# Attention with the keys' low part held once, GpSimd doubling the keys' high part, projections behind the scores, and a reordered opening

**Trace summary.** The page is one execution under the profiler, slowest core; times in us unless marked ns, Lnnn a source line. Parts: engine busy times, 40 slices in busy tenths (PEclk is TensorE's granted clock), DMA queues, the critical chain, the costliest instruction groups (busy, mean ns, idle before and its releaser), DMA issues.

```text
span 1329.5 us, 30682 instructions
## 1 busy us (share of the span) xinstructions
PE 1160.4 (87%) x11950; PEld 995.6 (75%) x11950; DVE 663.4 (50%) x1788; ACT 482.5 (36%) x1403; POOL 328.1 (25%) x552
## 2 busy tenths in 40 slices
PE   2169999999999999997768988999889998989998
PEld 0157777777777777776556787898878987879898
DVE  7676666666665554454564344543454423545211
ACT  4243344344434322223444333433343323434211
POOL 4248748359276272000350000000000000000000
PEclk9979999999999999998789989999899998999999
DMA  7564362463642522132131000001000010000000
GB/s 148 138 139 111 91 152 78 110 137 79 130 117 71 122 62 74 54 90 70 46 107 37 0 1 11 11 1 46 1 11 1 12 46 1 11 1 12 10 11 20
DMA packets 124928, 78.72 MB, mean 59 GB/s; under 512 B 92684, under 2 KB 117252, under 8 KB 124788
## 3 DMA queue, kind: packets, MB, share of 16 engines
q1 hardware_dynamic: 124788, 76.76, 23.2%
HBM read 62.58 MB, written 14.16 MB: 58 GB/s over the span
## 4 chain that ended last, share of the span: by engine, by line
PE 41%; DVE 6%; ACT 5%; issue 2%; DMA 0%; SPq 0%; ACTq 0%; DVEq 0%
PE bank L1021 21%; PE ybank L1021 10%; PE bank L1166 3%; ACT qks L1303 2%; DVE qks L1423 2%; PE bank L1151 2%; PE sbank L1140 2%; DVE mx L1458 1%; PE sbank L1141 1%; ACT probs L1316 1%; PE ybank L1242 1%; DVE h L1477 1%; ACT h L1323 1%; DVE on L1471 1%; PE bank L1179 0%
## 5 line engine op out<-in xcount | busy, mean ns | idle before, releaser
L1021 PE MATMUL bank<-us,wc 128*128 128x256 f32 x1152 | 161.2, 295 | 1.3 <-DVE h L1477 1.3
L1021 PEld LDWEIGHTS bank<-us,wc 128*128 128x128 f32 x1152 | 151.9, 200 | 3.6 <-DVE h L1477 2.0
L1021 PE MATMUL ybank<-wc,h 128*128 128x320 f32 x864 | 149.4, 321 | 0.0
L1477 DVE SCALAR_TENSOR_TENSOR h<-bank,h 128x512 fp32r<-128x512 f32 x72 | 49.8, 692 | 187.6 <-ACT h L1323 187.6
L1021 PEld LDWEIGHTS ybank<-wc,h 128*128 128x128 f32 x864 | 133.0, 195 | 0.2
L1316 ACT ACTIVATE probs<-sbank,nm 128x128 f32<-128x128 f32 (+5 forms) x84 | 53.4, 635 | 163.6 <-DVE nm L1459 163.6
L725 DVE SCALAR_TENSOR_TENSOR stt<-cbank,total,bd 120x120 f32<-120x120 f32 (+1 forms) x198 | 67.0, 339 | 72.6 <-PE cbank L506 62.5
L506 PE MATMUL cbank<-stt,phi 120*120 120x120 f32 (+1 forms) x374 | 83.6, 305 | 9.1 <-DVE stt L725 2.4
L1423 DVE TENSOR_TENSOR qks<-bank,qks 64x384 fp32r<-64x384 f32 x96 | 53.3, 555 | 74.3 <-ACT qks L1303 73.5
L384 POOL TENSOR_TENSOR invs<-invs,outer 128x31 f32<-128x31 f32 (+15 forms) x155 | 86.1, 555 | 12.1
L347 POOL TENSOR_TENSOR amask<-pack,hm 120x384 f32<-120x384 f32 (+1 forms) x66 | 53.4, 811 | 132.2 <-PE rot L449 132.2
(11 more groups left out here) (152 smaller groups left out, 2617.2 us busy)
## 6 DMA issues: line engine op xcount, KB each, us to landing
pack<-in_em SPq DMA_DIRECT2D x17, 720.0 KB, 6.5
rmask<-in_rz SPq DMA_DIRECT2D x60, 180.0 KB, 2.7
pack<-in_em SPq DMA_DIRECT2D x60, 120.0 KB, 2.3
decay<-in_wz SPq DMA_DIRECT2D x17, 255.0 KB, 3.4
vtok<-in_vn SPq DMA_DIRECT2D x6, 640.0 KB, 4.6
probs<-x_scratch SPq DMA_DIRECT2D x4, 960.0 KB, 5.4
out<-yst SPq DMA_DIRECT2D x24, 160.0 KB, 1.9
x_scratch<-ystage SPq DMA_DIRECT2D x60, 60.0 KB, 1.6
```

Source lines behind the costliest of these rows:

```text
L1021: m = nc.tensor.matmul(o, l, rr, start=first and n == 0, stop=last and n == len(pairs) - 1)
L1477: v.scalar_tensor_tensor(h2[:, i % 3, 1, :, :], o, 0.0, f(h2[:, i % 3, 0, :, :]), ALU.max, ALU.subtract)\
```

**Old kernel.**

| what | value |
|---|---|
| time, median of 3 runs | 1334.28 us (1330.8 to 1336.75) |
| profiled execution, its own time | 1331.27 us |
| its span in the profile | 1329.5 us |
| TensorE busy in the span | 1160.4 us (87%) |
| DVE, ScalarE, GpSimd busy | 663.4, 482.5, 328.1 us |
| 0 to 40 us: TensorE busy; DMA busy share, rate | 6.90 us; 0.74, 152 GB/s |
| 40 to 80 us: TensorE busy, granted clock | 12.10 us, 0.77 |
| 100 to 600 us: TensorE busy, granted clock | 478.99 us, 1.00 |
| 640 to 1200 us: TensorE busy in four stages of 140 us | 110.89, 128.71, 127.55, 125.53 us |
| GpSimd busy after 780 us | 0 |

**Computes.**

```python
# 1. recurrence over 768 steps, 4 batches x 8 heads, state 40 x 40 per head
for t in range(S):
    y[:, :, t] = einsum('bhd,bhde->bhe', rt, state)
    Sa = einsum('bhde,bhe->bhd', state, at)
    state = state * wt[:, :, None, :] - einsum('bhd,bhe->bhde', Sa, bt) + einsum('bhd,bhe->bhde', vt, kt)
# 2. x = y as (4, 768, 320); 4 experts of causal attention, the best 2 gated by softmax
for e in range(E):
    q, k, v = x @ wq[e], x @ wk[e], x @ wv[e]              # head size 64
    a = softmax(where(causal, -1e9, scale * (q @ k.T)))
    out += gate_e * (a @ v @ wo[e])
# 3. token and channel mixing
u = x + (relu(x.T @ w_tok1) @ w_tok2).T
out = u + relu(u @ w_ch1) @ w_ch2                          # 320 -> 1536 -> 320
```

**Modification.** In the opening, the loads of `hm`, of the unit matrices, of values, tokens, masks, the fourth group of keys and the fourth of decays stand ahead of the first store. The unit matrices come from a contiguous 32 x 32 input. ScalarE masks unit k + 1 before it copies unit k out of PSUM. GpSimd prepares units 11 to 15 behind the mask of unit 0.
In the attention, the low part of the keys is written to one half of the partitions only, and its product takes 64 rows. For batches 1 to 3 GpSimd copies the keys' high part to the other half; in batch 0 ScalarE still does. DVE follows each ScalarE copy. The projections stand right behind the scores of their step on every engine, and three of them come in earlier steps.

```diff
@@ prep_units
-    late = {-LEAD + 10: (11, 16), 0: (16, 19), ...
+    late = {-3: (11, 16), 0: (16, 19), ...
@@ recurrence, sync
+            sp.dma_start(hm[:, :], hm_d).then_inc(hm_in, 16)
             load_decay(0)
             load_keys(0)
-            sp.dma_start(hm[:, :], hm_d).then_inc(hm_in, 16)
...
             def load_unit_matrices():
-                sp.dma_start(invs[:, :, :], id_d[0:C, 0:C].partition_broadcast(P)).then_inc(mats_in, 16)
+                sp.dma_start(invs[:, :, :], eye_d.partition_broadcast(P)).then_inc(mats_in, 16)
...
+            load_unit_matrices()
+            load_rmask(0)
+            load_values(0)
+            load_vtok(0)
+            load_keys(3)
+            load_rmask(1)
+            load_values(1)
+            load_values(2)
+            load_decay(3)
             for k in ticks:
-                if k == -LEAD + 8:
-                    load_unit_matrices()
...
-                        load_values(0)
-                        load_vtok(0)
-                        load_values(1)
-                        load_values(2)
@@ recurrence, gpsimd
-            pool.wait_ge(hm_in, 16)
...
+                    else:
+                        pool.wait_ge(hm_in, 16)
@@ recurrence, scalar
+            zero(carry[:, :, :].rearrange("p x e -> p (x e)"))
             for k in range(-LEAD - 1, NUNIT + 3):
...
+                if k < -1:
+                    for f in small_units(k + 1):
+                        mask_small(f)
                 for f in small_units(k):
...
-                for f in small_units(k + 1):
-                    ... (the masks, now mask_small)
+                if k >= -1:
+                    for f in small_units(k + 1):
+                        mask_small(f)
@@ mixers, qk_fills
-        at = {2: ("q", 0, 0), 3: ("k", 0, 0), ATT - 1: ("q", 0, 1), ATT + 1: ("k", 0, 1),
+        at = {1: ("q", 0, 0), 2: ("k", 0, 0), 3: ("k", 0, 1), ATT - 1: ("q", 0, 1),
@@ mixers, gpsimd
+            for s in dup_pos:
+                _, a, x, pair, h = s
+                hs = slice(h * HALF, (h + 1) * HALF)
+                for el in range(2):
+                    pool.wait_ge(qk_hi, 2 * qk_pos[s] + el + 1)
+                    m = nc.gpsimd.tensor_copy(kh[(1 - el) * HD:(2 - el) * HD, el, hs], f(kh[el * HD:(el + 1) * HD, el, hs]))
+                m.then_inc(doubled, 1)
@@ mixers, tensor, scores
+                    if a > 0:
+                        pe.wait_ge(doubled, dup_pos["qk", a, "k", pair, u // (NBLK // 2)] + 1)
...
-                    m = mm(o[:, k0:k1], q, kl[:, e % 2, k0:k1], start=False, stop=not diag)
+                    m = mm(o[:, k0:k1], q[0:HD, :], kl[0:HD, e % 2, k0:k1], start=False, stop=not diag)
@@ mixers, the order of a step (the same on tensor, scalar, vector)
                         scores(a, n + 1)
+                    if a < B:
+                        for x, pair, h in qk_fills(j):
+                            qk(a, x, pair, h)
                     if m >= 0:
...
-                        for x, pair, h in qk_fills(j):
-                            qk(a, x, pair, h)
@@ mixers, scalar, qk
-                    for top in range(1 if x == "q" else 2):
-                        m = cp(dst[top * HD:(top + 1) * HD, el, :], o[el * HD:(el + 1) * HD, 0:HALF], ACT.Copy)
-                m.then_inc(free_a, 1)
+                    to = own_half(x, el)
+                    m = cp(dst[to * HD:(to + 1) * HD, el, :], o[el * HD:(el + 1) * HD, 0:HALF], ACT.Copy)
+                    if x == "k" and a == 0:
+                        m = cp(dst[(1 - to) * HD:(2 - to) * HD, el, :], o[el * HD:(el + 1) * HD, 0:HALF], ACT.Copy)
+                    m.then_inc(qk_hi, 1)
@@ mixers, vector, qk
-                o = drain(("qk", a, x, pair, h))
...
-                    for to in ((1,) if x == "q" else (0, 1)):
-                        fr = 0 if x == "q" else to
-                        m = v.tensor_tensor(lo[...], o[...], f(hi[...]), ALU.subtract)
+                    fr = own_half(x, el)
+                    dve.wait_ge(qk_hi, 2 * qk_pos["qk", a, x, pair, h] + el + 1)
+                    m = v.tensor_tensor(lo[...], o[...], f(hi[...]), ALU.subtract)
```

More of the change, by code:

```diff
@@ L60, in prep_units @@
 def prep_units(k):
-    late = {-LEAD + 10: (11, 16), 0: (16, 19), 1: (19, 22), 2: (22, 25), 3: (25, 28)}
+    late = {-3: (11, 16), 0: (16, 19), 1: (19, 22), 2: (22, 25), 3: (25, 28)}
     if k in late:
@@ L83, in recurrence @@
 def recurrence(nc, sems, em1, em2, rz, wz, vn, consts, x_dram, tri_dram, inv_dram, wqkvg, shared):
-    cmask_d, bd_d, hm_d, id_d, ones_d = consts
+    cmask_d, bd_d, hm_d, id_d, ones_d, eye_d = consts
     ident, xin, wraw, x_in, wraw_in = shared
@@ L242, in load_tinv @@
                 else:
-                    sp.wait_ge(zeroed, 1)
+                    sp.wait_ge(zeroed, 2)
                 xs = slice(matrix(units[0]), min(matrix(units[-1]) + 3, B * H))
@@ L273, in store_inverses @@
                 load_tinv(u, 0)
+            load_unit_matrices()
[7 more added lines that the diff above has]
+            load_decay(3)
             for k in ticks:
                 y = k - 3
-                if k == -LEAD + 8:
-                    load_unit_matrices()
                 if k == INV0:
                     store_inverses(0)
-                if live(k + 2):
+                if k >= 0 and live(k + 2):
                     load_rmask(k + 2)
                 q, i = divmod(k + LEAD + 5, PER)
-                if i == 0 and PW <= q < NG:
+                if i == 0 and PW + 1 <= q < NG:
                     load_decay(q)
                 q, i = divmod(k + LEAD + 4, PER)
-                if i == 0 and 3 <= q < NG:
+                if i == 0 and 4 <= q < NG:
                     load_keys(q)
@@ L615, in zero, with mask_small @@
                 cp(t, hm[:, 0:1].to_broadcast(list(t.shape)), ACT.Copy, scale=0.0).then_inc(zeroed, 1)
+            def mask_small(f):
+                u, g = unit(f)
+                R, nh = RW[g], HEADS[g]
+                act.wait_ge(scaled, f + 1)
+                if f >= PF:
+                    act.wait_ge(full, pos["N", f - PF] + 1)
+                for j in range(nh):
+                    last = cp(amaskn[0:R, f % PF, j, :], pack1[0:R, f // PER % P1, f % PER, AVEC, :], ACT.Copy, scale=hm[0:R, j:j + 1])
+                last.then_inc(amn_ready, 1)
+            zero(carry[:, :, :].rearrange("p x e -> p (x e)"))
             for k in range(-LEAD - 1, NUNIT + 3):
@@ L657, in _ @@
                     cp(nwut[0:R, m_ % 2, :], got(("WT", m_))[0:R, 0:P], ACT.Copy).then_inc(free_a, 1)
-                for f in small_units(k + 1):
[L659 to L666, removed]
+                if k >= -1:
+                    for f in small_units(k + 1):
+                        mask_small(f)
                 if k == -LEAD + 12:
                     zero(tinv[:, :, :].rearrange("p x t -> p (x t)"))
-                    zero(carry[:, :, :].rearrange("p x e -> p (x e)"))
         @block.vector
@@ L893, in mixers @@
                 fills.append(("s", a, n + 1))
+            if a < B:
+                fills += [("qk", a, x, pair, h) for x, pair, h in qk_fills(j)]
             if m >= 0:
@@ L903, in mixers @@
                     fills.append(("ot", a, late_turn(n)))
-                fills += [("qk", a, x, pair, h) for x, pair, h in qk_fills(j)]
                 fills += [("v", a, w) for w in v_fills(j)]
@@ L931, in mixers @@
     r_pos = {s: n for n, s in enumerate(ring)}
+    qk_pos = {s: n for n, s in enumerate([s for s in fills if s[0] == "qk"])}
+    dup_pos = {s: n for n, s in enumerate([s for s in fills if s[0] == "qk" and s[2] == "k" and s[1] > 0])}
     with ExitStack() as ctx:
@@ L996, in mixers @@
         full, free_v, free_a = sem("full"), sem("mfree_v"), sem("mfree_a")
+        qk_hi, doubled = sem("qk_hi"), sem("doubled")
         maxed, expd = sem("maxed"), sem("expd")
@@ L1014, in staged, with own_half @@
             return wt[:, at:at + math.prod(WPARTS[n][0].shape[2:])]
+        def own_half(x, el):
+            return 0 if x == "q" else el
         def hi_lo(a, b):
@@ L1301, in qk @@
                 for el in range(2):
-                    for top in range(1 if x == "q" else 2):
-                        m = cp(dst[top * HD:(top + 1) * HD, el, :], o[el * HD:(el + 1) * HD, 0:HALF], ACT.Copy)
-                m.then_inc(free_a, 1)
+                    to = own_half(x, el)
[3 more added lines that the diff above has]
+                    m.then_inc(qk_hi, 1)
+                act.wait_ge(qk_hi, 2 * qk_pos["qk", a, x, pair, h] + 2)
+                act.sem_inc(free_a, 1)
             def values(a, w):
@@ L1416, in qk @@
             def qk(a, x, pair, h):
-                o = drain(("qk", a, x, pair, h))
+                o = bank[r_pos["qk", a, x, pair, h] % RING2]
                 hi, lo = (qs, qs) if x == "q" else (kh, kl)
-                hs = slice(h * HALF, (h + 1) * HALF)
+                hs, to = slice(h * HALF, (h + 1) * HALF), 1 if x == "q" else 0
```

(12 more changed lines are left out.)

**Predicted.** The prediction took the first inversion's start on DVE as the opening's bound and TensorE, the busiest engine, with its waits, as the attention's. Sum: 1334 - 8 (opening) - 9 (attention) = 1317 us, range 1303 to 1330.

**Outcome.** The kernel now needs 1.5% less time.

| | before | after |
|---|---|---|
| time, median | 1335.16 us (4 runs) | 1312.69 us (4 runs, 1310.64 to 1319.07) |
| profiled span | 1329.5 us | 1308.9 us |
| TensorE busy in the span | 1160.4 us | 1188.1 us |
| first inversion starts | 42.98 us | 35.77 us |
| last store of the recurrence issued | 617.4 us | 612.8 us |

The ratio of the times is 0.9845, 95% interval 0.9803 to 0.9887. A batch is taken here from one copy out of `hn` to the same copy of the next batch. The part from the last store of the recurrence to the last output copy took 1326.0 - 617.4 = 708.6 us before and 1305.4 - 612.8 = 692.6 us after.

A forecast was written before the change was run, and what follows sets the result against it.

The forecast's parts named there:

- The opening: 8 us forecast: Opening: the first inversion starts near 35 us instead of 42.98 us; 8 us saved, carried to the end.
- about 5 us were forecast: Opening: with the masks first, the last triangular matrix comes about 5 us sooner.
- some 1.5 were forecast: Opening: triangular matrices come one per some 1.5 us, the pace of DVE and GpSimd, instead of some 1.9 us.
- near 35 us was forecast: Opening: the first inversion was expected to start near 35 us instead of 42.98 us.
- The loads placed ahead of the stores do cost: Opening: some 2.85 MB of loads ahead of the stores make about 14 us of queue, much in free time.
- a wait that the forecast named only in passing: Opening: GpSimd's 11.89 us wait for keys was said to shrink too, with no size given.
- The attention: 9 us forecast: Attention: net 9 us saved, from 18 us of waits removed and half of that given back.
- 18 us for the waits: Attention: 18 of TensorE's 27.1 us in eight waits for the low part of queries and keys are removed.
- the shorter DVE and ScalarE queues save little by themselves: Attention: the shorter queues of these two engines save little by themselves; no size given.
- Projections ahead of the channel products delay their drains: Attention: projections placed first delay the channel products' drains, one of two reasons why half of the 18 us is given back.
- 9 us as given back: Attention: half of the 18 us lost again to delayed channel-product drains and batch 0 waiting for its first transposes.

**Why the prediction was right in time and sign, and wrong in the attention.**

The prediction was 1317 us in a range of 1303 to 1330 us; measured were 1312.69 us, 22.5 us less than before. The kernel got faster because the new opening gave 8.1 us and the shorter work on queries and keys (half the copies for the keys, each followed at once by its subtraction) gave 55.5 us, of which the low product over 64 rows took 34.7 us back and the new order 5.9 us. The two terms of the forecast fared differently.

**The opening: 8 us forecast, 8.1 us measured.** The new opening alone took 1327.62 us against 1335.73 us for the kernel before (ratio 0.9936, 0.9918 to 0.9954). The last triangular matrix comes at 25.82 us instead of 30.48 us (about 5 us were forecast), because ScalarE's mask no longer stands behind its copy out of PSUM, and one matrix follows the other in 1.3 to 1.6 us (some 1.5 were forecast, 1.9 before). The inversion starts at 35.77 us instead of 42.98 us (near 35 us was forecast). The loads placed ahead of the stores do cost: the queue waits for the stores to land until 29.84 us, 4 us after the last matrix is out of PSUM, so that the last matrices are loaded only some 4 us sooner (issued at 33.41 us instead of 37.37 us). The other 3 us come from a wait that the forecast named only in passing. Before, the matrices were there at about 39.5 us, and DVE began 3.5 us later because it stood 10.78 us for `lmat` until 42.50 us, held up by GpSimd's mask of unit 0 behind its 11.89 us wait for keys. By these rows the matrices alone, coming sooner, would have saved nothing; GpSimd's new sequence was needed too. So the size of this term was met with the binding wait misread, which is in part luck. No run had the parts of the opening one by one.

**The attention: 9 us forecast, some 15 us measured (1335.7 - 8.1 - 1312.7), and the terms within were mis-sized in both directions.** The medians line up in a chain, one step at a time (the kernels of the third row and of the changed kernel ran beside the kernel before at 1335.3 and 1335.2 us, the others at 1335.7 us):

| step, each on top of the one above | time | step |
|---|---|---|
| kernel before | 1335.7 us | |
| the new opening | 1327.6 us | -8.1 |
| + keys' low part once, GpSimd's copies, each subtraction behind its own copy; order as before, low product over 128 rows | 1272.1 us | -55.5 |
| + low product over 64 rows | 1306.8 us | +34.7 |
| + projections right behind the scores (the changed kernel) | 1312.7 us | +5.9 |

- **The step that failed: 18 us for the waits, and "the shorter DVE and ScalarE queues save little by themselves".** The shorter work is the main cause of the measured gain. Halving the copies for the keys and letting DVE start behind each copy gives 55.5 us where nothing else is changed against it. In the traces of the kernel before and of the one in the third row of the table, the part behind the recurrence is 56.6 us shorter: 22.8 us of it are busy time of TensorE, which runs the same matmuls at a higher clock, and 33.8 us idle time. Of the idle time about 20 us are the waits that the forecast counted (27.1 us before, 6.6 us left in front of scores), near its 18; the waits in front of scores put down to ScalarE's queue fall from 10.4 to 3.7 us, and those for the low part in front of other products from 5.4 to 2.3 us. So the forecast's own waits were sized well, and what it left out, the clock above all, was larger. In the kernel before, letting DVE start behind the copy of each expert, with as many copies as before, alone gives 24.9 us (1310.42 against 1335.31 us). If the gains add, which was not tested, the rest, 1327.6 - 1272.1 - 24.9, some 30 us, belongs to fewer copies and subtractions and GpSimd's part together; GpSimd alone was not tried. I counted only TensorE's 27.1 us of waits marked with DVE's low part. I left out waits that the same queue causes under other names: while DVE took out a key's low parts for 2.26 us and then went on to gates, the maximum of a finished score lay behind them from 947 to 952 us, and the next score stood 3.26 us, put down to ScalarE's queue (the rows are below). I also left out what the waits do to the clock.
- **The clock was missing from the sum.** Before, a batch ran at a granted clock of 0.96 to 0.97 of full speed, with stretches of 10 us at 0.66, 0.83 and 0.85 next to the long waits. With the waits removed it is 1.00, the higher level of 2.4 GHz, and 6.3 of the 15.2 us that a batch lost are TensorE's own busy time. The Trainium skill, on the page TensorE: Matmul & The Clock Gate, section HAM oscillation — how this bites in real kernels, describes a kernel whose waits throttle the clock each time and tax the work behind them; this trace agrees in part. Behind a wait of 3.26 us sixteen matmuls took 3.76 us at a granted clock of 0.50 (at 954.61 us), and behind one of 2.63 us, at 931.87 us, the clock of the next 2 us was 0.51. But behind another wait of 2.63 us it stayed at 1.00, and the same sixteen matmuls took 2.13 us (at 762.81 us). With each subtraction behind its own copy alone, the three batches lost 12.2 us of idle time and only 3.5 us of busy time. So what a removed wait gives back in clock differs from place to place. The 22.8 us of busy time are put down to the clock because the matmuls are the same but for one in 4497.

The rows of before that carry these two points, from its timeline:

```profile
762.45 0.36 PE L1140 MATMUL sbank<-qks 128*128 128x256 f32 x1 [2.63 <-DVE qks L1423]
...
762.81 2.13 PE L1021 MATMUL bank<-us,wc 128*128 128x256 f32 x16
...
949.15 2.26 DVE L1423 TENSOR_TENSOR qks<-bank,qks 64x384 fp32r<-64x384 f32 x4 [2.11 <-ACT qks L1303]
...
952.33 0.42 DVE L1458 TENSOR_REDUCE mx<-sbank 128x1 f32<-128x256 f32 x1
...
953.74 0.66 PE L1140 MATMUL sbank<-qks 128*128 128x384 f32 x1 [3.26 <-ACTq L1319]
...
954.61 3.76 PE L1021 MATMUL bank<-us,wc 128*128 128x256 f32 x16
```

- **The cost that I did not see: the low product over 64 rows.** The forecast had no term for it. With 128 rows and a zero half instead, the same kernel takes 1277.21 us instead of 1312.69 us, and in the old order 1272.13 instead of 1306.8 us: 35 us in both. The 24 scores of a batch take 23.85 us with it and 14.67 us without, and in their timeline each weight load between 128-row and 64-row products starts only together with its own matmul, 0.32 to 0.42 us behind the start of the matmul ahead, and with 128 rows throughout at most 0.09 us behind it.
- **"Projections ahead of the channel products delay their drains": right in direction.** Together with the cheap copies the new order is a loss of 5.9 us beside the 64-row product, and of 5.1 us without it (1277.21 against 1272.13 us). The intervals of the ratios overlap a little in both cases, but the runs themselves do not (1304.83 to 1308.91 against 1310.64 to 1319.07 us, and 1267.86 to 1273.63 against 1275.55 to 1279.49 us), and every one of the last three batches is longer with the new order in both pairs of traces, by 1.8 to 3.0 us. The visible part is a wait of 2.1 us in each batch for the transposed inputs. With the old, slow copies the order alone gave 24 us (1311.49 against 1335.73 us). Order and cheap copies shorten the same waits in front of the scores, and their gains do not add.

So the forecast of 1317 us came near by luck: it took 18 us as removed where 55.5 were, and 9 us as given back where 34.7 + 5.9 = 40.6 were, and the two errors, 37.5 and 31.6 us, nearly cancel. That the waits at the scores would shrink was right; the size of the attention's term was not understood.

Left open: whether it is the load of 64 rows after 128 or that of 128 after 64 that costs more (both come together; in the trace the two start equally late, 0.41 and 0.42 us behind the start of the matmul ahead), what the parts of the opening are worth singly, and what GpSimd's copies are worth by themselves.

**What to carry to other kernels.**

A product over fewer rows was not a cheaper one here. Before halving the rows of one matmul among others of 128, see in the timeline whether its weight load still starts right behind the start of the matmul ahead; if not, a zero half written once keeps the 128 rows, and here that was worth 35 us of 1313.
A drain chain between a projection and its scores is worth more than the waits that carry its name: count what stands behind it in the same engine's queue, and the clock that TensorE loses after some of the waits.
Look at what an engine did right before the step that is to come sooner: DVE stood 10.78 us for `lmat`, and the matrices, which the forecast took for the limit of the inversion, had been there for 3.5 us.
Two cures for the same wait, moving work earlier and making it shorter, should be timed alone and together: here each was worth 24 us or more alone, and the move turned into a loss of some 5 us once the work was short.

**What the runs showed of the hardware that was not expected.**

- A weight load of 64 rows takes 0.18 us and one of 128 rows 0.19 us, but in a run of products of 128, 64, 128, 64 rows each load starts only together with its own matmul: 1.46 us for such a score up to its mask, 0.78 us with 128 rows throughout. The Trainium skill, on the page TensorE: Matmul & The Clock Gate, section LDWEIGHTS (loading the stationary operand), says that the time of a load goes by its columns and not by its rows, and the trace agrees (182/183/285 against 186/190/337 ns). In Part 3, The mechanism, the same page of the Trainium skill says that a load is pulled ahead of running matmuls where its group of rows does not conflict or the background buffer takes it. In these scores the 128-row loads start at most 0.09 us after the matmul ahead has started, and those between unequal rows 0.32 to 0.42 us after it.
- The clock at the start of the recurrence differs between executions of the same code: with the old opening it was 1.00 from 84 us on in one profile and 0.50 from 92 to 100 us in another. A difference of 3 us between two profiles there is not yet a finding; in this case the times of ten runs settled it.
